# Nine indirect writes of token numbers moved behind GpSimd's twelfth decay multiplication

## What was changed

The call of `file_tokens(t - 3)` leaves the loop over the twelve tiles. The same nine calls, in the same order, stand in a loop of their own behind it, ahead of the first gather. The three calls for the last tiles stay where they were, and so do all waits within `file_tokens`.

```diff
                     pool.wait_ge(no_ids_set, 1)
                     pool.dma_start(expert_ids.rearrange("(p n) o -> p (n o)", p=PART), no_ids[:]
                                    ).then_inc(no_ids_out, 16)
-                if t >= 3:
-                    file_tokens(t - 3)
+            for t in range(LATE):
+                file_tokens(t)
             last_row = pool.to_reg(TOKENS - 1)
             last_early = pool.to_reg(PART * LATE - 1)
```

## The program it belongs to

```python
def reference(**kwargs):
    ...
    attn_out = _attn_ref(**attn_kwargs)          # q, k, v: (2, 8, 768, 64)
    x = np.ascontiguousarray(attn_out.transpose(0, 2, 1, 3)).reshape(B * S, H * D)   # (1536, 512)
    x = _moe_ref(x=x, **moe_kwargs)
    return _moe2_ref(x=x, **moe2_kwargs)

# _attn_ref, for each position t
        state = gamma[None, :, None, None] * state + np.einsum('bhd,bhe->bhde', k[:, :, t], v[:, :, t])
        y[:, :, t] = scale * np.einsum('bhd,bhde->bhe', q[:, :, t], state)

# _moe_ref: 8 experts, w1 (8, 512, 1024), w2 (8, 1024, 512)
    expert_idx = np.argmax(logits, axis=1)
    ...
        if counts[e] < capacity:
            disp[e, counts[e]] = x[i]
            pos[i] = counts[e]
    ...
    h = np.maximum(np.einsum('ecd,edf->ecf', disp, w1), 0.0)
    y = np.einsum('ecf,efd->ecd', h, w2)
    ...
            out[i] = gate_w[i] * y[expert_idx[i], pos[i]]

# _moe2_ref: w_in (512, 2048), w_out (2048, 512)
    h = x @ w_in
    g = h * (1.0 / (1.0 + np.exp(-h)))
    return (g @ w_out).astype(np.float32)
```

## The kernel as it stood

| what | value |
|---|---|
| median of three runs | 543.05 us (542.97 to 546.51) |
| the profiled execution's own time | 544.14 us |
| its span | 542.0 us |
| TensorE matmul, busy | 509.1 us (94%) |
| VectorE, busy | 306.2 us (56%) |
| ScalarE, busy | 239.9 us (44%) |
| GpSimd, busy | 101.3 us (19%) |
| share of TensorE in the chain that ended last | 88% |

### One profiled run, no edit

How to read it: one execution, slowest core, us unless ns; L and a number is a source line. 1 busy time by engine, 2 the same in 40 slices (tenths; PEclk the granted TensorE clock), 3 DMA queues, 4 the chain that set the end, 5 groups by cost and what they waited for, 6 DMA issues and landing times.

```text
span 542.0 us, 9236 instructions
## 1 busy us (share of the span) xinstructions
PE 509.1 (94%) x3340; PEld 444.6 (82%) x3340; DVE 306.2 (56%) x586; ACT 239.9 (44%) x431; POOL 101.3 (19%) x95
## 2 busy tenths in 40 slices
PE   4978887999999999999899999999999999999993
PEld 3857666999999999999778888888888888888882
DVE  2785866686877767867563534454343535444320
ACT  1323522665675665666643434353333435343220
POOL 3314332140430412403381000021000003000002
PEclk9997987999999999999999999999999999999997
DMA  8999941947638557476385232234322235200002
GB/s 299 306 213 350 274 174 36 341 136 281 205 134 299 190 185 261 162 259 231 113 143 91 79 119 114 77 117 128 145 77 77 79 119 192 78 1 0 1 0 77
DMA packets 20796, 83.51 MB, mean 154 GB/s; under 512 B 6334, under 2 KB 6590, under 8 KB 13600
## 3 DMA queue, kind: packets, MB, share of 16 engines
q1 hardware_dynamic: 16560, 76.04, 43.0%
q0 software_dynamic: 3248, 6.69, 3.3%
q10 hardware_dynamic: 960, 0.39, 0.3%
HBM read 78.00 MB, written 6.35 MB: 156 GB/s over the span
## 4 chain that ended last, share of the span: by engine, by line
PE 88%; DVE 4%; DMA 3%; issue 3%; POOL 1%; POOLq 0%; ACT 0%; DVEq 0%
PE up_ps L960 14%; PE up_ps L962 14%; PE up_ps L961 14%; PE acc_ps L967 10%; PE acc_ps L961 8%; PE acc_ps L960 8%; PE acc_ps L962 8%; PE acc_ps L968 5%; DMA tile_in<-qkv 2%; PE sc_ps L824 2%; PE y_ps L861 1%; PE tp_ps L954 1%; DMA ct<-consts 1%; PE y_ps L838 1%; PE st_ps L853 1%
## 5 line engine op out<-in xcount | busy, mean ns | idle before, releaser
L671 DVE TENSOR_TENSOR w_lo<-stage,w_hi 128x1024 fp32r<-128x1024 f32 x112 | 142.9, 1282 | 0.1
L504 ACT CAST w_hi<-stage 128x1024 fp32r<-128x1024 f32 x112 | 115.8, 1041 | 0.0
L803 DVE TENSOR_TENSOR act_out<-up_ps,act_out 128x512 f32<-128x512 f32 x48 | 33.2, 692 | 143.5 <-ACT act_out L576 143.5
L576 ACT ACTIVATE act_out<-up_ps 128x512 f32<-128x512 f32 x48 | 28.7, 598 | 159.7 <-PE up_ps L962 159.7
L967 PE MATMUL acc_ps<-h_two,w_hi 128*128 128x432 f32 x256 | 82.5, 374 | 0.0
L960 PE MATMUL up_ps<-mid_hi,w_lo 128*128 128x512 f32 x192 | 75.8, 395 | 2.3 <-issue 1.9
L962 PE MATMUL up_ps<-mid_hi,w_hi 128*128 128x512 f32 x192 | 75.7, 394 | 0.0
L961 PE MATMUL up_ps<-mid_lo,w_hi 128*128 128x512 f32 x192 | 75.7, 394 | 0.0
L961 PE MATMUL acc_ps<-w_lo,h_two 128*128 128x512 f32 x192 | 75.3, 392 | 0.0
L960 PE MATMUL acc_ps<-w_hi,h_two 128*128 128x512 f32 x192 | 74.9, 390 | 0.0
L960 PE MATMUL up_ps<-x_two,w_lo 128*128 128x216 f32 x256 | 72.0, 281 | 2.9 <-DVE x_two L748 2.9
(11 more groups left out here) (126 smaller groups left out, 706.7 us busy)
## 6 DMA issues: line engine op xcount, KB each, us to landing
stage<-experts SPq DMA_DIRECT2D x32, 1024.0 KB, 5.7
stage<-dense SPq DMA_DIRECT2D x24, 1024.0 KB, 4.8
tile_in<-qkv SPq DMA_DIRECT2D x24, 512.0 KB, 10.0
token_rows<-x_wt SPq DMA_DIRECT2D x12, 256.0 KB, 11.5
out_sb<-decay SPq DMA_DIRECT2D x4, 256.0 KB, 7.9
act_out<-decay SPq DMA_DIRECT2D x2, 256.0 KB, 7.1
rows<-token_rows,pick POOLq DMA_INDIRECT x18, 5.8
ct<-consts ACTq DMA_DIRECT2D x1, 240.5 KB, 5.9
```

Of the source, the lines that this page charges most:

```text
L504: nc.scalar.copy(w_hi[:, ring, :, :], src).then_inc(hi_done, 1)
L576: nc.scalar.activation(act_out[:, g % 2, :], up_ps[:, g % 2, :], ACT.Sigmoid).then_inc(sig_done, 1)
L671: nc.vector.tensor_tensor(w_lo[:, ring, :, :], src, w_hi[:, ring, :, :].bitcast(F32), ALU.subtract).then_inc(lo_done, 1)
L803: nc.vector.tensor_tensor(act_out[:, g % 2, :], up_ps[:, g % 2, :], act_out[:, g % 2, :], ALU.mult).then_inc(silu_done, 1)
```

## Measured

Slower: a run takes 1.2% more time than it did.

The changed kernel takes 549.75 us (median of four runs, 547.9 to 553.65), the kernel before 543.01 us beside it (median of four runs too). The ratio is 1.0124 with a 95% interval of 1.0077 to 1.017: slower by 1.2%, or 6.7 us. The profiled execution took 548.27 us with a span of 546.1 us, 4.1 us more than the span before (542.0 us).

A forecast was written before the change was run, and what follows sets the result against it. Tile loads were taken to pace attention, and TensorE, busy 94% of the span, the passes behind. The terms 10.6 - 2.5 - 1 + 2.5 - 1.5 gave 8.1 us more, forecast 551 us, range 546 to 555.

The forecast's parts named there:

- the ninth write would be issued later by eight times a write's issue: At the hand-over behind attention: eight times 1.32 us, so the ninth indirect write is issued 10.6 us later.
- what attention wins, 1.5 us (0 to 3): In attention: DMA time won because small packets no longer run beside the tile loads, 1.5 us, range 0 to 3.
- 2.5 us absorbed before the positions' load: Between ninth write and positions' load: possible queueing behind other loads would be gone, absorbing about 2.5 us of the delay.
- way to the other side: Attention and hand-over: 4 us won, 6 us absorbed, leaving about 543 us; within 1% was given 0.20.
- the slower placing: At the hand-over: TensorE places gathered rows slower behind idle time, about 2.5 us more for both groups.
- the slack: Behind the placing: ScalarE took up placed rows 1.0 us late, waiting for the table; 1 us of delay absorbed.
- the sum of 8.1 us: Whole kernel: delay 10.6, minus 2.5 and 1 absorbed, plus 2.5 slower placing, minus 1.5 won in attention.

## Review

### Why the prediction was right or wrong

The time came as predicted (549.75 us against 551, slower by over 1%), and its main reason holds: the hand-over from attention to the first expert pass loses more than attention wins. That the number came so close is luck. Two terms of the sum were far off in opposite directions; with one of the two put right alone, it would have come to 540 or 557 us, outside its range of 546 to 555.

**The main cause.** Nine indirect writes of 128 four-byte token numbers land more slowly than GpSimd issues them: issued from 57.59 us on, most of them 1.27 us apart, they were done at 78.25 us, 20.66 us for nine or 2.3 us each. Moved behind attention's last decay multiplication, all nine stand between attention and the first expert pass, where TensorE has little else to do: it waits 13.4 us for the rows that depend on them. With 16 instead of 128 numbers in each write, at the same place, the load of the first expert's positions, which waits for the writes, came 8.1 us earlier, and the kernel took 541.05 us, no longer than the kernel before beside it (ratio 1.000), instead of 1.24% longer. With the nine writes left out altogether it took 535.25 us.

**Right: the ninth write would be issued later by eight times a write's issue.** 10.6 us were predicted. It was 11.41 us, measured from the last multiplication, mainly since the first write took 1.84 us instead of 1.01. But the issue is not what the hand-over waited for: from the last multiplication to the positions' load it took 21.86 us instead of 7.41, 14.45 us longer, where the prediction had 10.6 - 2.5 = 8.1.

**Wrong: what attention wins, 1.5 us (0 to 3).** It won 12.16 us, from 68.55 to 56.39 us at the last multiplication. The step that failed was to take "every multiplication waits for its tile load, none for the write ahead of it" to mean that the writes hardly cost. They did not hold up GpSimd; they held up the loads that GpSimd waited for. The loads had moved 245 GB/s in the stretch of 20 to 40 us at a DMA share of 1.01, and moved 355 GB/s at 0.96 without the writes. Writes of 16 numbers, issued at the old place with the old waits, brought the multiplication to 59.09 us. So it is the number of elements, not the order on GpSimd, that slowed the loads. The Trainium skill, "DMA: Bandwidth & Descriptors", section "Issuing engines are not separate DMA queues", says that transfers started by SyncE, ScalarE or GpSimd run on the same 16 DMA engines and interleave; the two rates agree with it.

**Wrong in sign: 2.5 us absorbed before the positions' load.** The prediction took the 5.22 us between the ninth issue and that load for queueing behind other loads, which would be gone. It grew to 8.30 us with the DMA engines nearly idle (share 0.03 in the stretch of 60 to 70 us, 0.00 from 71 to 79), since the writes issued before it were still landing: four such writes were done 10.44 us after the issue of the first, nine after 20.66. With 16 elements each it was 1.06 us. The Trainium skill, "DMA: Bandwidth & Descriptors", section "Anatomy of one DMA — SWDGE (gpsimd) path", gives a DMA issued by GpSimd about 2.0 us plus its bytes over 436 GB/s; an estimate from that page puts 512 bytes, and 64 as well, some 2 us after their issue. The ninth write of 16 numbers agrees (1.90 us from its issue to the load that waits for it); the ninth of 128 does not (9.26 us, with eight ahead of it), and nor do the last three writes in the kernel that leaves the nine out (median 3.6 us). There the measurement decides.

The prediction's way to the other side, 4 us won and 6 us absorbed, was right in its first half only: three times as much was won, and nothing was absorbed. Its "about 543 us" also leaves out the slower placing of 2.5 us; with that the same sum comes to 545 us.

**Right: the slower placing and the slack.** For TensorE's placing behind idle time 2.5 us were predicted; it took 5.73 us instead of 3.77 (+1.96). The granted clock, 0.87 in the stretch of 70 to 90 us before, was 0.66 there after: with TensorE waiting 13.4 us, more of the stretch lay at the lower of its two levels (1.2 of 2.4 GHz). The 1 us of slack against the table, predicted as absorbed, was absorbed, and 0.5 us more.

**Not foreseen: the first pass.** It took 1.51 us longer to its first result. The second gather, which hangs on the last three tiles' writes, came no later behind the pass's first product than before (7.5 us, before 7.9). What changed is where the lower clock fell. Before, the first 6 us of the pass ran at a granted clock of 0.50, and the gathered rows were there when TensorE came to them. After, they ran at 1.00; TensorE came sooner, waited 2.4 us for the rows, and then had 0.50 from 109.27 to 112.68 us. With five writes left between the tiles and four moved, the first product came 3.0 us earlier than in the kernel before, and the first pass lost 3.4 us in the same way; the kernel took 542.17 us, the same as the kernel before (541.27 us).

Term by term against the trace, the sum of 8.1 us had 10.7 us too little gain and 5.5 us too little delay in landing, 0.8 us too little in issue, 0.5 us too much in placing, 0.5 us too little slack and no first pass. These errors leave +4.1 us between the two profiled executions. The medians differ by 6.7 us: the profiled execution before lies 1.1 us above its median, the one after 1.5 us below. What stays open is why the runs after spread from 547.9 to 553.65 us. The two longer ones had a lower mean granted clock (0.974 and 0.972, against 0.978 and 0.979), but where in the kernel it was lower no trace shows.

### What to carry to other kernels

Small indirect writes that an engine never waits for may still be what slows the loads it does wait for; compare the GB/s of a busy stretch with and without them, not the waits of the issuing engine (here 42.9 and 41.9 us in total, while the stretch became 12.16 us shorter). Before moving such writes together, multiply their number by the time one takes to land behind the others, not by the time of its issue (here 2.3 us against 1.3), and ask what else there is to do at the new place. A saving at one hand-over counts only if the next one, here the second gather, can follow.

### What the runs showed of the hardware that was not expected

Nine indirect writes of 128 numbers of four bytes, issued one behind the other, were done 20.66 us after the first was issued, four of them after 10.44 us: 2.3 and 2.6 us each, or about 18 to 20 ns an element. Writes of 16 numbers were done as fast as GpSimd issued them. GpSimd's issue hardly depends on the number: 0.96 us for 128 and 0.84 us for 16. Beside the tile loads eight writes of 128 numbers cost 12.16 us, though all nine together carry 4.6 KB. With no loads beside them they show as next to no busy DMA time: the DMA share was 0.03, at 4 GB/s, while seven of them were issued, and 0.00 from 71 to 79 us, while the last were still landing. So the trace does not show where they spend the time, in a queue or on the way to HBM. Whether the cost lies in the size of an element or in the closeness of the addresses was not tried.
